# A unit's six result tiles taken in two blocks of three in an attention, mixture and feed-forward kernel

## The diff under test

TensorE takes result tiles 0, 1 and 2 of the unit before between the fifth and the sixth up product, and tiles 3, 4 and 5 between the sixth and the seventh. VectorE takes the results of tiles 0, 1 and 2 together, ahead of `sum_22`, where `sum_22` stood ahead of the second residue (in the leaky units ahead of the first) and the results of tiles 1 and 2 came later.

```diff
@@ VectorE, unit
                 sum_12(k, u)
                 low(k, u, 1, 0, 0, b_b)
-                sum_22(k, u)
                 low(k, u, 2, 1, 0, b_c[u])
                 tile_result(prev, 0)
+                tile_result(prev, 1)
+                tile_result(prev, 2)
+                sum_22(k, u)
                 low(k, u, 3, 1, 1, b_c[1 - u])
-                tile_result(prev, 1)
                 lows_before(k, (2,))
                 gating(k, 2)
-                tile_result(prev, 2)
                 tile_result(prev, 3)
@@ TensorE, unit
                 product(c_bank, u, S4, B22, False).then_inc(c_done, 1)
+                if not at_start:
+                    for tile in range(TILES // 2):
+                        down(k - 1, 1 - u, tile)
                 pe.wait_ge(u2_copied, k + 1)
                 operand_ready(k, 5)
                 product(a_bank, u, S3, T3, False).then_inc(a_done, 1)
@@
                 else:
-                    for tile in range(TILES):
+                    for tile in range(TILES // 2, TILES):
                         down(k - 1, 1 - u, tile)
                 pe.wait_ge(c22_done, k + 1)
```

## The program it belongs to

```python
x = attn_out.transpose(0, 2, 1, 3).reshape(2304, 512)
# mixture: E = 8 experts, F = 1024, P the shares after 8 rounds of row and column scaling
for e in range(E):
    h = np.maximum(x @ w1[e], 0.0)
    ye = h @ w2[e]
    out += P[:, e:e + 1] * ye
# feed-forward, d_ff = 2048
h = out @ w_in
g = np.maximum(0.01 * h, h)
return g @ w_out
```

## Baseline

| | us |
|---|---|
| time, median of 3 runs | 1979.44 (1979.21 to 1980.2) |
| the profiled execution's own time | 1979.7 |
| its span | 1977.9 |
| TensorE matmul busy (PE) | 1963.8 (99%) |
| GpSimd busy (POOL) | 1683.1 (85%) |
| VectorE busy (DVE) | 1192.2 (60%) |
| ScalarE busy (ACT) | 586.5 (30%) |

### Profiler output for the unedited kernel

How to read it: one execution, slowest core, us unless ns; L and a number is a source line. 1 busy time by engine, 2 the same in 40 slices (tenths; PEclk the granted TensorE clock), 3 DMA queues, 4 the chain that set the end, 5 groups by cost and what they waited for, 6 DMA issues and landing times.

```text
span 1977.9 us, 33598 instructions
## 1 busy us (share of the span) xinstructions
PE 1963.8 (99%) x11080; PEld 1762.3 (89%) x11080; DVE 1192.2 (60%) x2453; ACT 586.5 (30%) x1378; POOL 1683.1 (85%) x2123
## 2 busy tenths in 40 slices
PE   8999999999999999999999999999999999999999
PEld 6689999999999999999999999999999999999998
DVE  8988755555556555555555655555555576766765
ACT  8962222222222222222222222222222233433432
POOL 3358899888889899888888988899998898999984
PEclk9999999999999999999999999999999999999999
DMA  5412222112223221211212333212112133222231
GB/s 176 151 61 70 70 69 69 64 66 72 65 73 86 75 75 64 74 64 64 72 66 74 82 94 114 72 67 71 64 64 74 64 88 99 80 96 75 68 103 54
DMA packets 90345, 155.56 MB, mean 79 GB/s; under 512 B 43552, under 2 KB 53280, under 8 KB 90272
## 3 DMA queue, kind: packets, MB, share of 16 engines
q1 hardware_dynamic: 90272, 154.71, 24.7%
HBM read 145.24 MB, written 9.44 MB: 78 GB/s over the span
## 4 chain that ended last, share of the span: by engine, by line
PE 95%; ACT 3%; DVE 1%; issue 1%; ACTq 0%; POOL 0%; DVEq 0%; POOLq 0%
PE bank L1430 17%; PE bank L1431 17%; PE bank L1429 17%; PE bank L1345 15%; PE bank L1348 15%; PE bank L1347 15%; ACT sc L648 2%; ACT pt_sb L662 1%; DVE sc L910 0%; DVE sc L889 0%; PE bank L1318 0%; ACT x_raw L668 0%; PE bank L1286 0%; ACT pt_sb L657 0%; DVE esum_eps L904 0%
## 5 line engine op out<-in xcount | busy, mean ns | idle before, releaser
L475 POOL TENSOR_TENSOR up_lo<-stage_up,up_hi 128x256 fp32r<-128x256 f32 x826 | 588.4, 750 | 9.4
L1345 PE MATMUL bank<-x_hi,up_hi 128*128 128x384 f32 x1680 | 562.9, 335 | 0.0
L1348 PE MATMUL bank<-x_hi,up_lo 128*128 128x384 f32 x1680 | 562.8, 335 | 0.0
L1431 PE MATMUL bank<-down_hi,hs_lo 128*128 128x512 f32 x1440 | 562.6, 391 | 0.0
L1430 PE MATMUL bank<-down_lo,hs_hi 128*128 128x512 f32 x1440 | 562.3, 391 | 0.0
L1347 PE MATMUL bank<-x_lo,up_hi 128*128 128x384 f32 x1680 | 562.1, 335 | 0.0
L1429 PE MATMUL bank<-down_hi,hs_hi 128*128 128x512 f32 x1440 | 560.0, 389 | 0.0
L995 DVE SCALAR_TENSOR_TENSOR acc<-bank,gate,acc 128x512 f32<-128x512 f32 x516 | 387.1, 751 | 251.6 <-PE bank L1431 250.8
L775 ACT ACTIVATE hs_hi<-bank 128x384 fp32r<-128x384 f32 x384 | 188.5, 491 | 881.7 <-PE bank L1348 756.7
L486 POOL TENSOR_TENSOR down_lo<-stage_down,down_hi 128x256 fp32r<-128x256 f32 x480 | 343.1, 748 | 9.6
L1345 PEld LDWEIGHTS bank<-x_hi,up_hi 128*128 128x128 f32 x1680 | 315.4, 188 | 5.9 <-DVE bank L1102 0.6
(11 more groups left out here) (124 smaller groups left out, 1538.9 us busy)
## 6 DMA issues: line engine op xcount, KB each, us to landing
stage_up<-w_up SPq DMA_DIRECT2D x120, 512.0 KB, 3.3
stage_down<-w_down SPq DMA_DIRECT2D x120, 512.0 KB, 3.3
qk<-qk SPq DMA_DIRECT2D x15, 576.0 KB, 3.7
v_nat<-v SPq DMA_DIRECT2D x16, 320.0 KB, 3.2
x_mem<-x_turned SPq DMA_DIRECT2D x72, 64.0 KB, 2.6
xr<-x_mem SPq DMA_DIRECT2D x18, 256.0 KB, 4.4
result<-acc SPq DMA_DIRECT2D x16, 256.0 KB, 4.4
result<-acc SPq DMA_DIRECT2D x4, 128.0 KB, 2.4
```

The costliest lines, as they stand in the source:

```text
L475: last = g.tensor_tensor(up_lo[s][:, part], raw(op), up_hi[s][:, part], ALU.subtract)
L1345: m.matmul(to[:, 0:W], up_hi[s][:, w], x_hi[:, x], start=first and c == 0, stop=False, skip_group_check=True)
L1348: last = m.matmul(to[:, 0:W], up_lo[s][:, w], x_hi[:, x], start=False, stop=c == 1, skip_group_check=True)
L1431: last = m.matmul(to[:, :], hs_lo[s][:, h], down_hi[s][:, w], start=False, stop=f == 1)
```

## A guess before measuring

TensorE was taken to bound the kernel, with no idle time to remove; the later sum was to cost 0 us per unit, 119 times, giving 1979.5 us, range 1977 to 1982.5.

## Measured

The edit cost 0.87% of the run time.

The changed kernel takes 1997.05 us (median of 4 runs, 1995.58 to 1997.71) against 1979.81 us before. The ratio is 1.0087 with a 95% interval of 1.0075 to 1.0098: slower, by 17.2 us. The profiled execution took 1996.85 us, with a span of 1995.1 us.

The account below looks back on a forecast made before the run.

Parts of the forecast that it names:

- no idle time to remove: TensorE from 240 to 1000 us: busy 760.00 of 760.00 us, so reordering the same matmuls can save nothing.
- a unit could lose a few hundredths of a microsecond where the engines meet differently: Matmul pace on TensorE: the fast-side case, a unit shorter by a few hundredths of a microsecond; chance of faster 0.07.
- The late sum: VectorE's second-half sum: starts near 5.4 us after the fifth product, ends 3.2 us before it is wanted; 0 us per unit.
- The slack before: Time between the second half's sum and the seventh product wanting it in the kernel before: about 7.6 us.
- Strongest way to the other side: Five token-set or layer changes: casts 4 to 5 us later, fourth and fifth products wait about 1 us each; 1985 us.

## Review

### Why the prediction was wrong

Forecast was 1979.5 us and no difference; measured 1997.05 against 1979.81 us, slower by 17.2 us. The main cause is two costs of about equal size. (1) TensorE's pace behind a change between matmuls of 384 and 512 columns, of which a unit has twice as many as before: a steady unit grew from 15.507 to 15.573 us with no idle time, 7.9 us in 119 units. With an extra change of width on TensorE alone, other engines untouched, the kernel took 1988.54 us against 1979.37 with units of 15.574 us, and with up products of 512 columns, as wide as the tiles, a unit took 17.680 us in either order. (2) Waits in a few single units, 8.7 us and another 0.5, because VectorE's sum for the second half of the hidden columns came late and held up other work of VectorE and ScalarE: with VectorE's order alone the kernel took 1989.14 us, with units of 15.507 us and TensorE waiting 7.0 us for `copy_t1` (ScalarE's copy for which the fourth product waits).

- *TensorE bounds the kernel, and there is no idle time to remove.* Right: 760.00 of 760.00 us busy before. But the step from there failed: that the same matmuls in another order cost the same. The prediction counted gaps and took the pace of matmuls as fixed. It named that "a unit could lose a few hundredths of a microsecond where the engines meet differently", meant a gain, and did not multiply by 119. It was 0.066 us, and a loss; and the meeting of engines had no part in it: with VectorE's and ScalarE's programs as before it was there, with VectorE's new order alone it was not. The trace before held it: behind the last tile of a block, a product's first matmul starts at 1003.57 and the next product's at 1004.63, 1.06 us, where a product in the middle takes 1.04.
- *The late sum starts 5.4 us behind the fifth product and is ready 3.2 us before the seventh product wants it, so nothing waits.* Right for steady units: the sum starts 5.38 us behind the fifth product (1009.03 against 1003.65) and ends 3.4 us before the seventh product starts, and TensorE never waits for it, though ScalarE is idle for 4.69 us until it comes. (The slack before was given as 7.6 us; its rows give 7.4.) What failed is that only the seventh product's wait was compared, and only in a steady unit. The sum also stands ahead of later, unrelated work in two queues: on ScalarE 12 gathers (3.99 us) in the unit of the gate's logits and casts of the next set's operands in two others; on VectorE the steps of the gate's scaling, for which ScalarE has to wait before it scales the first accumulator in the seventh unit (that began 10.8 us behind the unit's first tile matmul, before 7.5 us, and 1.0 us of the difference is the earlier start of the tiles in a unit). The slack to look for was that of `copy_t1` behind all this, and it was short: in the kernel before, in the unit behind the gathers, `copy_t1` ended at 138.6 us and the fourth product began at 139.4, 0.8 us later. Moving this work ahead of the sum in the changed kernel took the waits away and left units of 15.57 us: 1990.20 us.
- *Strongest way to the other side: casts late at five changes of token set or layer, about 1 us each, 1985 us.* Named in part: late casts did delay TensorE, but in fewer places and not by this path. Two of the five changes, those between token sets of the leaky layer, cost 1.28 and 1.32 us, the other three nothing; the fourth product waited not for its operands but for `copy_t1`, which stands behind the casts on ScalarE's queue and, through ScalarE's last rectified part, behind the residues on VectorE's. The two dearest places, 3.39 and 2.08 us, were in the gate's computation and not in the prediction. That the time came out beyond even the 1985 us is the sum of these and of the pace.
- *Range and chances.* The range ended at 1982.5 us, below the 1985 us that the prediction itself gave for its way to the other side, and 7% for slower rested on the lack of idle time in steady units. A change that lets a sum come 4 us later, with other queues' work behind it, and doubles the changes of width, had two ways to lose and none to win.

The clock had a part in one wait. In the unit behind the first tiles TensorE stood still for 2.16 us, and then ran for some 3 us at a granted clock of 0.50 (1.2 GHz): up matmuls started every 0.32 us in place of 0.173, which with the tile matmuls behind them makes about 1.5 of the 8.7 us. The Trainium skill, "TensorE: Matmul & The Clock Gate", section "What's actually happening", says that the array's clock has a full and a half rate, set by how busy it has been. The trace agrees in the two rates: 1.00 at 138 us, 0.50 at 144 us and 1.00 again at 146 us. But a standstill of this length does not always bring the half rate: with VectorE's order alone TensorE stood still for 2.82 us at the same place, and the clock stayed at 1.00.

### What to carry to other kernels

On an engine that is never idle, compare the start-to-start time of its instructions at every place in a unit, not only its gaps: an order that alternates between matmul widths more often pays for each change, here 0.066 us for one change there and back, times the number of units. When a result is moved to a later place, look at each in-order queue that waits for it, and at all that stands behind that wait, above all in the few units with extra work; what does not need the result goes in front of the wait. A slack computed for the steady unit says nothing of those few.

### What the runs showed of the hardware

- Behind a change from 512 to 384 columns the next six matmuls took 0.171, 0.175, 0.178, 0.185, 0.176 and 0.182 us from start to start (means over the 87 units from 300 to 1650 us of the kernel before) against a steady 0.1733. Behind a change from 384 to 512 the first nine took 0.229, 0.233, 0.236, 0.224, 0.231, 0.236, 0.228, 0.232 and 0.231 against 0.2267. Behind a block of only six 512-column matmuls the next six of 384 took 1.044 us in all, in place of 1.066. With 512 columns everywhere nothing of it was seen: each start-to-start was 0.2267. Why TensorE does so is open; no run here shows it.
- The steady paces themselves are above the columns at 2.4 GHz, 160 and 213 ns for 384 and 512: 173 and 227 ns. The Trainium skill, "TensorE: Matmul & The Clock Gate", section "Wait — 56ns, not 53.3ns?", gives about 2.5 ns over the columns' time, 215.7 ns at 512 columns. The measurement here is 11 ns higher, with a new weight load for each matmul, and decides.
- The stretch from the last result's end to the end of the span was 2.7 us before, 3.8 in the changed kernel and 4.3 us with the side work ahead of the sum (1984.34 plus 0.69 to 1989.3). The same stores land there; the cause of the difference was not looked for.
